# Order of the first loads and turns of a windowed attention, and the engine that makes its first distance tables

### Which function is being tuned?

```python
def _attn_ref(q, k, v, n_global, n_local):          # B=2, H=8, S=768, D=64
    scores = (1 / sqrt(D)) * q @ k.T                # per batch and head
    rel = pos[:, None] - pos[None, :]
    is_global = pos[None, :] < n_global             # 8
    is_local = (rel >= 0) & (rel < n_local)         # 96
    dist = where(is_global & ~is_local, n_local, abs(rel))
    scores = scores - slopes[head] * dist           # slopes = 2 ** (-8 (h + 1) / H)
    scores = where(is_global | is_local, scores, -1e9)
    a = exp(scores - max(scores)); a = a / (sum(a) + 1e-9)
    return a @ v

x = attention output as (B, S, H * 64)
x = _moe_ref(x, ...)    # 8 experts, 512 -> 1024 -> 512; each token goes to one expert or to the one before it
return _moe2_ref(x, ...)  # mixing with the previous token, then sigmoid(xr @ w_r) * (relu(xk @ w_k)^2 @ w_v)
```

### Which lines change?

In the first pass SyncE issues the values of the first batch (six transfers) ahead of the queries and keys of the second batch (four transfers). The four turns of the second batch, made in the first pass at pairs 2, 3, 4 and 5 before, are made at pairs 3, 4, 5 and 5: those of `FIRST_LATE` stand behind the turning of the probabilities on TensorE and behind the exponentials of their pair on ScalarE, those of `FIRST_SECOND` where `turn_others` had them. The first two distance tables (`window_bias(0, hh)`) are made by VectorE, at the head of its pass, instead of by ScalarE. TensorE no longer waits for the turned queries and keys ahead of reading the flag `windowed`; it waits for them in `begin`.

```diff
--- before.py
+++ after.py
@@ -292,7 +292,6 @@
         window_set = sem("window_set")
         dve_chain = sem("dve_chain")
         dist_set = sem("dist_set")
-        near_set = sem("near_set")
         qk_in = [sem(f"qk_in{b}") for b in range(B)]
         v_got = [sem(f"v_got{b}") for b in range(B)]
         qk_turned = sem("qk_turned")
@@ -464,6 +463,8 @@
 
 
         TURN_SECOND = {2: 0, 3: 1, 4: 2, 5: 3}
+        FIRST_SECOND = {4: 1, 5: 2}
+        FIRST_LATE = {3: 0, 5: 3}
         TURN_NEXT = {7: 0, 8: 1, 9: 2, 10: 3}
 
         EARLY_X = {8: 0, 9: 1, 10: 2, 11: 3}
@@ -538,9 +539,9 @@
             load_head(sp, q_in, q_tok, 0, 0, 0)
             load_head(sp, k_in, k_tok, 0, 0, 0)
             load_head(sp, q_in, q_tok, 0, 0, 1)
+            load_v(0, 0)
             load_qk(0, 1)
-            for b in range(B):
-                load_v(0, b)
+            load_v(0, 1)
 
             def reload_qk(hp, b):
                 sp.wait_ge(qk_turned, hp * (4 * B) + 4 * b + 4)
@@ -810,12 +811,15 @@
                     cols = win_cols(s % QT)
                     if hp == HP - 1 and s in EARLY_X:
                         set_xt(EARLY_X[s])
-                    if s in TURN_SECOND:
-                        set_qk_t(hp, 1, TURN_SECOND[s])
+                    second = TURN_SECOND if hp else FIRST_SECOND
+                    if s in second:
+                        set_qk_t(hp, 1, second[s])
                     if s in TURN_NEXT and hp < HP - 1:
                         set_qk_t(hp + 1, 0, TURN_NEXT[s])
                     for hh in range(2):
                         exp_unit(hp * UNITS + 2 * s + hh, 2 * s + hh, cols, prob_w[:, (hp * PAIRS + s) % 3, hh, 0:cols])
+                    if hp == 0 and s in FIRST_LATE:
+                        set_qk_t(0, 1, FIRST_LATE[s])
                     if s == 6 and hp < HP - 1:
                         set_bias(hp + 1)
 
@@ -840,8 +844,6 @@
             act.wait_ge(consts_pool, 6)
             fill_zeros()
             with act.If(fits == 1):
-                act.wait_ge(near_set, 1)
-                set_bias(0)
                 for hp in range(HP):
                     windowed_heads(hp)
             with act.Else():
@@ -1024,7 +1026,6 @@
                 link(ts(seen, key_w, par[:, 0:1], -BIG, ALU.is_ge, ALU.mult))
                 nc.vector.tensor_copy(windowed[:, :], par[:, 7:8]).then_inc(window_set, 1)
                 link(stt(out=dist_w, in0=seen, scalar=par[:, 2:3], in1=far, op0=ALU.min, op1=ALU.max))
-                nc.vector.sem_inc(near_set, 1)
 
             window_distances()
 
@@ -1082,6 +1083,9 @@
                     nc.vector.tensor_copy(xt[:, j, :, :], x_bank(j).rearrange("p (d t) -> p d t", d=DK)).then_inc(xt_set[1], 1)
 
             def window_pass():
+                dve.wait_ge(consts_pool, 6)
+                for hh in range(2):
+                    ts(window_bias(0, hh), dist_w, slopes[:, hh:hh + 1], None, ALU.mult).then_inc(bias_set, 1)
                 for g in range(HP * PAIRS):
                     hp, s = g // PAIRS, g % PAIRS
                     if s == 0:
@@ -1552,7 +1556,7 @@
 
                 def turn_others(g):
                     hp, s = g // PAIRS, g % PAIRS
-                    for turns, before, h, b in ((TURN_SECOND, 4, hp, 1), (TURN_NEXT, 8, hp + 1, 0)):
+                    for turns, before, h, b in ((TURN_SECOND if hp else FIRST_SECOND, 4, hp, 1), (TURN_NEXT, 8, hp + 1, 0)):
                         if s in turns and h < HP:
                             pe.wait_ge(qk_t_set, hp * (4 * B) + before + turns[s])
                             turn_qk(h, b, turns[s])
@@ -1571,6 +1575,9 @@
                             turn_others(n)
                         if 0 <= n - LAG_T < LAST:
                             turn_probs(n - LAG_T)
+                        if n in FIRST_LATE:
+                            pe.wait_ge(qk_t_set, 4 + FIRST_LATE[n])
+                            turn_qk(0, 1, FIRST_LATE[n])
                         if 0 <= n - LAG_PV < LAST:
                             values(n - LAG_PV)
 
@@ -1597,7 +1604,6 @@
             for j in range(4):
                 turn_qk(0, 0, j, first_bank(j))
             warm_up(bank_c[:, 1, :], 1)
-            pe.wait_ge(qk_t_set, 4)
             pe.wait_ge(window_set, 1)
             fits = pe.value_load(windowed[0:1, 0:1], min_val=0, max_val=1)
             with pe.If(fits == 1):
```

### What did one profiled run look like?

How to read it: one execution, slowest core, us unless ns; L and a number is a source line. 1 busy time by engine, 2 the same in 40 slices (tenths; PEclk the granted TensorE clock), 3 DMA queues, 4 the chain that set the end, 5 groups by cost and what they waited for, 6 DMA issues and landing times.

```text
span 519.2 us, 9188 instructions
## 1 busy us (share of the span) xinstructions
PE 499.0 (96%) x2873; PEld 424.8 (82%) x2874; DVE 330.8 (64%) x686; ACT 258.5 (50%) x577; POOL 149.1 (29%) x200
## 2 busy tenths in 40 slices
PE   6899999899699999999999999999999999999997
PEld 6678888786478888888888888889889889989985
DVE  2677777865774273829383974658388368459691
ACT  3767675643073282837474855567433362452410
POOL 7066001612042122222121332305153153234300
PEclk9999999999699999999999999999999999999999
DMA  9998556773047156656473893211003002000101
GB/s 156 268 253 178 118 118 178 245 260 124 25 132 294 40 175 229 222 182 243 181 274 136 293 398 153 89 57 61 1 1 122 0 2 95 26 0 0 62 0 61
DMA packets 71862, 70.76 MB, mean 136 GB/s; under 512 B 51008, under 2 KB 51024, under 8 KB 71824
## 3 DMA queue, kind: packets, MB, share of 16 engines
q1 hardware_dynamic: 65232, 54.60, 35.0%
q0 software_dynamic: 3824, 12.35, 6.6%
q10 hardware_dynamic: 2768, 3.35, 2.0%
HBM read 58.74 MB, written 11.54 MB: 135 GB/s over the span
## 4 chain that ended last, share of the span: by engine, by line
PE 89%; DVE 5%; SPq 2%; issue 2%; DMA 1%; ACT 0%; DVEq 0%; ACTq 0%
PE bank_a L1626 10%; PE bank_a L1628 10%; PE bank_a L1627 10%; PE bank_c L1626 8%; PE bank_c L1628 8%; PE bank_c L1627 8%; PE bank_b L1628 4%; PE bank_b L1627 4%; PE bank_b L1626 4%; PE bank_b L1458 4%; PE bank_c L1472 3%; PE bank_b L1662 3%; PE bank_c L1471 3%; PE bank_a L1448 2%; PE bank_t L1411 2%
## 5 line engine op out<-in xcount | busy, mean ns | idle before, releaser
L1265 DVE TENSOR_TENSOR w_lo<-mix_w,w_hi 128x1024 fp32r<-128x1024 f32 x64 | 74.6, 1217 | 0.1
L875 ACT ACTIVATE w_hi<-mix_w 128x1024 fp32r<-128x1024 f32 x64 | 64.3, 1062 | 12.0 <-issue 12.0
L1626 PE MATMUL bank_c<-w_hi,hid_hi 128*128 128x512 f32 x128 | 52.8, 412 | 0.0
L794 ACT ACTIVATE region<-region,neg_max 128x256 f32<-128x256 f32 (+1 forms) x96 | 46.0, 482 | 13.2 <-DVE neg_max L1049 13.1
L1626 PE MATMUL bank_a<-w_hi,xe_hi 128*128 128x512 f32 x128 | 51.5, 402 | 0.6 <-DVE xe_lo L1271 0.6
L1628 PE MATMUL bank_a<-w_hi,xe_lo 128*128 128x512 f32 x128 | 50.1, 391 | 0.0
L1628 PE MATMUL bank_c<-w_hi,hid_lo 128*128 128x512 f32 x128 | 50.0, 391 | 0.0
L1627 PE MATMUL bank_a<-w_lo,xe_hi 128*128 128x512 f32 x128 | 49.9, 390 | 0.0
L1627 PE MATMUL bank_c<-w_lo,hid_hi 128*128 128x512 f32 x128 | 49.9, 390 | 0.0
L726 POOL DMA_INDIRECT y_tokens<-region,row_out x17 | 25.2, 1485 | 71.5 <-ACT region L915 70.5
L1286 DVE TENSOR_TENSOR hid_lo<-bank_b,hid_hi 128x512 fp32r<-128x512 f32 x32 | 22.1, 691 | 35.8 <-ACT hid_hi L908 18.1
(11 more groups left out here) (312 smaller groups left out, 1214.1 us busy)
## 6 DMA issues: line engine op xcount, KB each, us to landing
mix_w<-in_moe_w SPq DMA_DIRECT2D x64, 512.0 KB, 5.8
region<-in_q SPq DMA_DIRECT2D x16, 192.0 KB, 4.2
region<-in_v SPq DMA_DIRECT2D x16, 192.0 KB, 2.9
x_rows<-x_tok POOLq DMA_DIRECT2D x4, 768.0 KB, 5.6
out<-region SPq DMA_DIRECT2D x12, 256.0 KB, 2.0
region<-in_k SPq DMA_DIRECT2D x15, 192.0 KB, 4.5
region<-y_tokens ACTq DMA_DIRECT2D x9, 256.0 KB, 2.8
mix_w<-in_moe_w_k SPq DMA_DIRECT2D x4, 512.0 KB, 6.4
```

The costliest lines, as they stand in the source:

```text
L794: nc.scalar.activation(src, src, ACT.Exp, bias=neg_max[:, c:c + 1], scale=-1.0, accum_out=row_sum[:, c:c + 1]).then_inc(probs_ready, 1)
L875: nc.scalar.activation(w_hi[s][:, piece(n)], raw[:, piece(n)], ACT.Copy).then_inc(w_hi_split, 1)
L1265: tt(w_lo[s][:, piece(n)], raw[:, piece(n)], w_hi[s][:, piece(n)], ALU.subtract).then_inc(w_split[n], 1)
L1626: mm(out, lhs[0], rhs[0], start=first, stop=False)
```

### What were the times without the change?

| | |
|---|---|
| median of 3 runs | 522.05 us (519.28 to 525.17) |
| profiled execution, its own time | 520.92 us |
| its span in the trace | 519.2 us |
| busy in the span | PE 499.0 us (96%), DVE 330.8 us (64%), ACT 258.5 us (50%), POOL 149.1 us (29%) |
| TensorE busy from 12 to 18 us | 3.87 of 6.00 us |
| TensorE busy from 35 to 65 us | 28.66 of 30.00 us |
| DMA rate over the span | 136 GB/s |

### What was predicted before the run?

The prediction took the start of the attention pass to be bound by its loads. From 522.05 us, -0.2 for the load order and +1.0 for the turns, with the tables about zero, gave 522.9 us, range 519.5 to 525.8.

### Faster or slower?

Slower: a run takes 0.57% more time than it did.

The kernel after takes 524.66 us (median), the kernel before 520.45 us in the same set of runs. The ratio is 1.0057, with a 95% interval of 1.0038 to 1.0075: about 3 us slower (0.0057 x 520.45), at least 2.0 and at most 3.9. The medians are 4.2 us apart and the means 2.8 us (521.65 and 524.43), because ten of the 37 runs of the kernel before took over 523 us. The profiled execution took 526.48 us, its span is 524.8 us; 5.6 us longer than the span before, more than the runs differ as a rule, so that its stretches are read for what happens and not summed to the result.

A forecast was written before the change was run, and what follows sets the result against it.

The forecast's parts named there:

- The late load: Start of attention: same fourteen transfers must land before the first values product, at about 17.5 against 17.66 us; gain about 0.2 us.
- The earlier start: Start of attention: VectorE makes the tables, first scores and distances come up to 1 us sooner, worth about zero at the end.
- The turns behind the load: Between first values product and pair 6's scores: three turns fall there, last copy after two exponentials; scores 1.0 us later.
- Carried to the end: Behind pair 6's scores: TensorE is nearly always busy, so the 1.0 us delay carries through.
- The sum: Whole kernel: 522.05 - 0.2 + 1.0 = 522.9 us, within 1%.
- within 1% was the likely case: Whole kernel: time within 1% of the kernel before, chance 0.89; faster by over 1% 0.05, slower by over 1% 0.06.
- The mechanism named for a slower time: Second batch's keys land 2 us later, every turn waits for its copy, 4 to 6 us; about 528 us; slower 0.06.

### Why was the prediction right in its sum's direction and too small in size?

The main cause: the change moves the second batch's turns out of TensorE's wait for the late load and to behind it. That has two costs. TensorE has less to do while it stands, so that its clock falls to half, and the turns come in series later. Both kernels also have a small add of VectorE that is held at times until an operation of GpSimd ends. With that add replaced in both by a reciprocal, which is not held, the changed one took 524.77 us and the one before 521.00 us; keeping TensorE at work in the stand with 20 spare transposes gave 522.78 us. So of 3.8 us the clock is 2.0 us, and the turns with the rest are 1.8 us (by the means 1.8 and 1.1 us of 2.9 us). Moving the turns alone, with loads and tables as before, already took 1.0050 of the kernel before (1.0018 to 1.0082), where the whole change takes 1.0057.

- **The late load: right.** It was forecast that the new order only changes which of fourteen transfers comes last, and that it lands at 17.5 us instead of 17.66 us. It landed at 17.60 us. The changed kernel with the old order of loads put back took 1.0062 of the kernel before (1.0025 to 1.0098), so no gain from the order is seen.
- **The earlier start: right in time, wrong in worth, and in part not from the tables.** It was forecast that with the tables on VectorE the first scores and distances come up to 1 us sooner. The first scores began 1.0 us earlier (10.61 us instead of 11.58 us), but with the tables put back on ScalarE they still began at 10.74 us: they owe it to the wait that TensorE no longer makes ahead of reading the flag. The tables brought only the distances forward, from 12.37 to 11.31 us. It was said that the earlier start only lengthens the stand, the time in which TensorE waits for the late load, and is worth zero. This is the step that failed, together with the turns that leave the stand empty. The stand went from 1.44 to 2.86 us, but it was not free: from 14 to 18 us TensorE was busy 0.9 us instead of 2.2 us, and the granted clock went from 1.00 to 0.50 and stayed there until after 22 us. That is the term that the sum lacked, 2.0 us by the medians above, twice the 1.0 us that it had for the turns. With the tables put back on ScalarE the stand was still 1.8 us, the clock still fell, and the kernel took 1.0056 of the kernel before (1.0022 to 1.0091): the tables add to the stand but don't decide it.
- **The turns behind the load: right in size where the clock holds.** They were taken as 1.0 us at the scores of pair 6, the first scores behind the four turns, because the last turn's copy now comes behind two exponentials. With the clock held and no add held these scores began 1.14 us later than in the kernel before with the same edit (24.19 and 23.05 us), right behind that copy, which ended at 24.13 us. With the clock fallen they began 4.05 us later (27.10 us).
- **Carried to the end: right.** The lag at pair 6, 4.05 us, was 4.05 us at the last gate product of the attention, some 95 us later.
- **The sum.** -0.2 + 1.0 us was forecast, about 3 us were measured (ratio 1.0057, 1.0038 to 1.0075). The forecast of 522.9 us started from 522.05 us, where the kernel before took 520.45 us in the set that was measured. That 1.6 us brings the forecast nearer to the 524.66 us than its reasoning does, and is luck. The time of 524.66 us lies in the range of 519.5 to 525.8 us, and within 1% was the likely case. The mechanism named for a slower time (keys that land 2 us later) did not happen.

The Trainium skill, page "TensorE: Matmul & The Clock Gate", Part 1, says that hardware gates TensorE's clock between 1.2 and 2.4 GHz by how busy the engine has lately been. The trace agrees: 0.50 and 1.00 of full speed, lower behind a stand of 2.86 us, full behind one of 1.44 us. The same page of the Trainium skill says, of the warm-up of the clock, that its penalty is under 1% of a typical kernel's span. The fall here came in the middle of the kernel and cost 2.0 of 521 us, 0.4%. That is in this range too, but it is over half of the 3.8 us between the two kernels.

What stays open: of the 1.8 us that remain with the clock held, the traces show 1.1 us up to the end of the attention, and 0.5 us from a stand of TensorE in the routing ahead of the experts, whose cause stays open. The split between clock and turns is good to about 1 us: at pair 6 the traces give 2.6 us to the clock and 1.2 us to the turns, with 0.27 us for a load that landed later. The turns alone moved did not show the clock's fall in every run, so how the loss divides in that kernel is open. The loads and the tables moved together without the turns were not tried. In the trace of the kernel before with the reciprocal, the late load landed at 17.99 us instead of 17.66 us, and its scores of pair 6 began 0.3 us later than in the trace of the plain kernel before.

### What carries over to other kernels?

Work that fits into an engine's wait for a load is worth more than its own time on TensorE: look at the busy time in the stretches ahead of the load, and count a lower clock for some microseconds behind it where the change empties them. Making the work ahead of a fixed arrival faster lengthens the stand in front of it (1.8 us with the tables on ScalarE, 2.86 us with them on VectorE); no run here shows that this alone costs time, but such a stand is to be looked at and not set to zero. Before judging a change of half a per cent, find the operations whose duration varies (here a 0.17 us add that at times takes 2.4 us) and compare the two kernels without them. See also what the edit that removes them costs elsewhere: here it made the experts, which it does not touch, 2.4 us longer in all three kernels.

### What did the runs show of the hardware that had not been expected?

A 128x6 float32 add of VectorE (TENSOR_SCALAR) was held until GpSimd's running operation ended: 2.34 us at 27.21 us beside GpSimd's 2.36 us at 27.16 us, 1.02 us at 30.90 us beside a cast that ended at 31.89 us. In the traces of the kernel before and the changed one all six held adds ended 0.02 or 0.03 us behind GpSimd's operation. A 128x6 reciprocal inside the same kind of GpSimd operation took 0.18 us. The Trainium skill, page "SBUF — State Buffer", section "SBUF: two separate sides", says that VectorE and GpSimd share one pair of ports that is locked, not split, for a whole instruction, for VectorE's operations in a two-port mode among others. The held add agrees with that, and the free reciprocal fits an operation outside that mode, though no run here shows the mode itself.

Such a collision is dear by what it does to TensorE. In the kernel with 20 spare transposes and the add left as it was, one add of 2.36 us at 32.42 us let TensorE stand for 2.05 us up to 37.03 us, and its clock was 0.50 from 38 to 48 us with the engine fully busy. The runs of that kernel stood in two groups more than 3 us apart (522.5 to 523.7 us, and 526.7 to 530.4 us). With the add replaced by a reciprocal all runs lay between 522.08 and 523.32 us.
